# Clustered attention ahead of two dense layers: tiles are transposed two steps behind the scores in place of three, and a head's value products start one block sooner

### What does this kernel compute?

```
q_assign = argmax(q_n . c_n);  k_assign = argmax(k_n . c_n)
mask   = q_assign[..., :, None] == k_assign[..., None, :]
scores = where(mask, scale * q @ k.T, -1e9)
attn   = exp(scores - max(scores));  attn = attn / (sum(attn) + 1e-9)
x = attn @ v                                  # to (1536, 512)
x = softplus(x @ moe_w_in) @ moe_w_out        # 512 -> 2048 -> 512
x = rational(x @ moe2_w_in) @ moe2_w_out      # 512 -> 2048 -> 512
```

### What was edited?

```diff
-VFIRST = 5
-LAG = 3
+VFIRST = 4
+LAG = 2
```

### Where does the old version spend its time?

One profiled execution on the slowest core, in us unless ns is written; L12 is line 12 of the kernel. 1 busy time (PEld: TensorE's weight loads), 2 busy tenths in 40 slices (PEclk: granted clock), 3 DMA queues, 4 the chain that ended last, 5 costly groups with the idle time before them and its releaser, 6 DMA issues.

```text
span 773.9 us, 11810 instructions
## 1 busy us (share of the span) xinstructions
PE 762.8 (99%) x3789; PEld 597.1 (77%) x3789; DVE 516.4 (67%) x880; ACT 459.9 (59%) x826; POOL 260.4 (34%) x270
## 2 busy tenths in 40 slices
PE   7999999999999999999999999999999999999997
PEld 4777677777766888888888888888888888888886
DVE  6888888898765533343334444698777877787775
ACT  4888887888865232333233323376666666666663
POOL 1655655555554930000001444442222222222222
PEclk9999999999999999999999999999999999999999
DMA  8756746755512310000000332200000100010001
GB/s 217 186 123 165 190 104 167 190 148 125 137 38 69 113 38 0 1 1 0 1 1 27 95 95 94 82 15 0 1 1 0 55 1 0 1 54 0 0 0 54
DMA packets 24401, 50.17 MB, mean 65 GB/s; under 512 B 3920, under 2 KB 5968, under 8 KB 24368
## 3 DMA queue, kind: packets, MB, share of 16 engines
q1 hardware_dynamic: 24368, 49.76, 24.5%
HBM read 26.25 MB, written 3.15 MB: 38 GB/s over the span
## 4 chain that ended last, share of the span: by engine, by line
PE 97%; DVE 2%; DMA 0%; ACT 0%; issue 0%; POOL 0%; DVEq 0%; ACTq 0%
PE bank_s L1176 34%; PE bank_o L1083 17%; PE bank_t L1083 17%; PE bank_o L1056 9%; PE bank_t L1038 9%; PE bank_s L1014 8%; PE bank_o L990 1%; DVE neg_max L752 1%; PE bank_o L998 0%; PE bank_o L1007 0%; PE bank_s L1083 0%; DVE probsT L772 0%; DVE stage L947 0%; DMA cen_sb<-in_cen 0%; PE bank_s L1154 0%; PE bank_t L965 0%
## 5 line engine op out<-in xcount | busy, mean ns | idle before, releaser
L460 POOL TENSOR_TENSOR g_lo<-el_q,g_hi 128x512 fp32r<-128x512 f32 x48 | 62.5, 1302 | 198.9 <-ACT g_hi L654 198.9
L395 POOL TENSOR_SCALAR probs<-probs,row_inv 128x768 f32<-128x768 f32 x96 | 85.9, 908 | 86.0 <-DVE row_inv L765 86.0
L521 ACT ACTIVATE probs<-bank_s,neg_max 128x768 f32<-128x768 f32 x96 | 85.7, 899 | 5.1 <-DVE neg_max L752 4.9
L752 DVE TENSOR_REDUCE neg_max<-bank_s 128x1 f32<-128x768 f32 x96 | 87.2, 950 | 0.4 <-PE bank_s L1014 0.4
L1038 PEld LDWEIGHTS bank_t<-ident,probs 128*128 128x128 f32 x576 | 66.1, 141 | 24.3 <-POOL probs L395 12.3
L1038 PE MATMUL bank_t<-ident,probs 128*128 128x128 f32 x576 | 82.2, 278 | 1.6 <-ACT probsT L532 0.9
L440 POOL TENSOR_TENSOR win_lo<-stage,win_hi 128x512 fp32r<-128x512 f32 x16 | 21.2, 1322 | 184.4 <-DVE win_hi L879 184.4
L1014 PE MATMUL bank_s<-k_op,q_op 80*128 80x384 f32 (+1 forms) x384 | 81.1, 353 | 1.8 <-ACT probs L521 1.8
L1176 PE MATMUL bank_s<-g_hi,wout_lo 128*128 128x512 f32 x192 | 76.1, 396 | 0.0
L1083 PE MATMUL bank_o<-x_hi,win_lo 128*128 (+1 forms) x192 | 75.7, 394 | 0.0
L1176 PE MATMUL bank_s<-g_lo,wout_hi 128*128 128x512 f32 x192 | 75.6, 394 | 0.0
(11 more groups left out here) (135 smaller groups left out, 1486.7 us busy)
## 6 DMA issues: line engine op xcount, KB each, us to landing
stage<-in_w SPq DMA_DIRECT2D x32, 256.0 KB, 2.8
stage<-in_m SPq DMA_DIRECT2D x32, 256.0 KB, 2.7
k_op<-k_hi SPq DMA_DIRECT2D x32, 192.0 KB, 3.0
q_op<-q_hi SPq DMA_DIRECT2D x16, 384.0 KB, 4.4
k_op<-k_lo SPq DMA_DIRECT2D x16, 192.0 KB, 4.9
q_op<-q_lo SPq DMA_DIRECT2D x16, 192.0 KB, 4.9
v_sb<-in_v SPq DMA_DIRECT2D x16, 192.0 KB, 2.4
out<-stage SPq DMA_DIRECT2D x12, 256.0 KB, 2.2
```

Source lines behind the costliest of these rows:

```text
L395: pool.tensor_scalar(probs[:, t % 4], probs[:, t % 4], row_inv[:, t % 4:t % 4 + 1], 1.0, ALU.mult, ALU.mult).then_inc(normed, 1)
L460: pool.tensor_tensor(g_lo[:, f % NG], el_q[:, f % 4], g_hi[:, f % NG].bitcast(F32), ALU.subtract).then_inc(r_ready, 1)
L521: act.activation(probs[:, t % 4].rearrange("p (i n) -> p i n", i=2), bank_s[:, 2 * (t % 2):2 * (t % 2) + 2, 0:HALF], ACT.Exp, bias=neg_max ...
L752: dve.tensor_reduce(neg_max[:, t % 4:t % 4 + 1], bank_s[:, 2 * (t % 2):2 * (t % 2) + 2, 0:HALF], mybir.AxisListType.XY, ALU.max, negate=Tr ...
```

### How long did it take before?

| what | value |
|---|---|
| time, median of 3 runs | 776.25 us (775.72 to 776.33) |
| profiled execution, its time | 775.99 us |
| profiled execution, its span | 773.9 us |
| TensorE busy | 762.8 us, 99% of the span |
| VectorE / ScalarE / GpSimd busy | 516.4 / 459.9 / 260.4 us |
| chain that ended last, by engine | PE 97%, DVE 2% |
| granted TensorE clock, mean | 0.998 |

### What did the forecast say?

The prediction took TensorE to bound the attention. A pair loses 4 x 0.8 + 1.8 + 1.2 = 6.2 us, over some 7 of 8 pairs 44 us, so 776 + 44 = 820 us, between 800 and 834.

### Faster or slower?

New time over old: 1.068, so slower.

The changed kernel took 828.9 us (median of 4 runs, 827.9 to 829.27) against 776.26 us before on the same chip: 1.068 times as long, 95% interval 1.066 to 1.069, or 52.6 us more. The first dense product into the `bank_t` banks starts at 240.2 us in the trace before and at 292.8 us after. That is the whole 52.6 us, so all of it lies in the attention.

The account below looks back on a forecast made before the run.

Parts of the forecast that it names:

- TensorE bounds the attention and can only lose: Attention: TensorE busy through all 40 us; no engine loses work, so only about a microsecond of end idle can be won.
- A plain block grows by 0.8 us, from 4.32 to about 5.1 us: Plain attention block: first transpose waits for GpSimd's scaled tile, starting at 117.60 instead of 116.80, in every block.
- The 0.2 us allowed between the scaled tile and the transpose: Ahead of a block's first transpose: about 0.2 us for wake-up and weight load after the tile is ready at 117.40.
- The start of a pair loses 1.8 us, the block after it 1.2 us: Pair start: GpSimd splits weights before scaling, about 1.8 us; next block: VectorE's cluster search precedes the copy, estimated 1.2 us.
- A pair loses 6.2 us: Each pair in the attention: 4 x 0.8 + 1.8 + 1.2 = 6.2 us lost, over some 7 of 8 pairs.
- The sum, 820 us: Whole kernel: 44 us lost over some 7 pairs, 776 + 44 = 820 us, between 800 and 834; slower 0.94.
- The term left at zero: TensorE's clock: idle that brings it down would add to the loss; no size was given.
- The other side, a faster tail through the earlier value products: Loop settles with guard and scaling a block earlier, TensorE stays full, tail shortens: about 774 us; faster given 0.03.

### Why was the prediction right, and what it left out?

The main cause is a new wait, and it is shown. With two tiles of lag the first transpose of a block needs probabilities that GpSimd scales within that same block, and TensorE waits 36.5 us for them in all, where it had waited 0.5 us. Behind it stands a loop: second transpose, VectorE's copy of it, guard, inverse, scaling, first transpose, value products, second transpose. With VectorE's guard and inverse moved ahead of that copy, and nothing else changed, the kernel took 801.0 us in place of 828.9 us, and the wait fell to 17.9 us. With the lag back at three tiles and the value products still one block early the wait was 0.5 us again.

- *TensorE bounds the attention and can only lose.* Right. TensorE was busy for all of a 40 us stretch before and for 34.76 us of it after.
- *A plain block grows by 0.8 us, from 4.32 to about 5.1 us.* Right: 5.05 us. Of the growth 0.51 us is TensorE's wait for the scaling, as the timeline shows it ahead of the first transpose. The rest isn't in that figure: from the start of the scores to the first transpose it was 1.50 us before (119.62 to 121.12) and is 2.17 us now (139.99 to 142.16), that is 1.67 us of scores that nothing overlaps at their end, and 0.5 us of wait; and the first transpose lasts 0.81 us to the next matmul in place of 0.75 us. So in this block the wait costs about 0.23 us more than its row shows. The 0.2 us allowed between the scaled tile and the transpose had no row behind it; here it is about 0.07 us (142.09 to 142.16).
- *The start of a pair loses 1.8 us, the block after it 1.2 us.* Right, and for the reason given: GpSimd splits weights ahead of the scaling, and in the block after it VectorE's cluster search stands ahead of the copy. At one pair start the scores and the wait last 148.38 - 145.04 = 3.34 us in place of 1.50, which is 1.84 us. In the block behind it they last 154.93 - 152.36 = 2.57 us, 1.07 us more. With GpSimd's split of weights moved behind the scaling the kernel took 816.67 us.
- *A pair loses 6.2 us.* Right. From one pair's cluster scores to the next it is 33.4 to 33.5 us where the clock stays up (115.77 to 149.18, 149.18 to 182.70), and it was 27.4 us before (39.68 to 121.87 for three pairs): 6.1 us.
- *The sum, 820 us.* 9 us low, and inside the range. The term left at zero was the clock; the prediction named it only as a thing that would add. In 4 us stretches of the trace the granted clock fell at four of the seven pair starts (a dip), which costs 1.7 us each, and early in the attention (16 to 28 us) it cost 3.4 us in place of 1.7 us: 8.6 us in all. The lengths of the pairs give a little less for a dip: the two pairs from 45.79 to 115.77 us, with two dips, last 69.98 us, two without (115.77 to 182.70) 66.93 us, so 1.5 us each. With TensorE kept busy by transposes of no use at the pair starts alone the kernel took 822.78 us, and the dips there were gone. The early 1.7 us is not shown to come from the change: in the kernel with the added transposes it was gone as well, though nothing was added there.
- *The other side, a faster tail through the earlier value products.* It didn't come. From the last scores to the first dense product into `bank_t` it was 240.2 - 223.5 = 16.7 us before and is 292.8 - 274.9 = 17.9 us now, with a wait of 2.30 us for the scaling. The earlier value products by themselves, with the lag left at three, made the kernel 800.84 us, through a wait for VectorE's copy that the changed kernel doesn't have; the two constants hang together.

The account closes roughly: 36.0 us of waits more than before, 46 waits at the one block's 0.23 us more each (10.6 us), and 8.6 us of clock make 55 us, against 52.6 us measured. The shares are my sums from the rows of one trace. No kernel with all of them taken away was run, and none with the shorter lag alone.

VectorE's part is one of order alone. In the timeline of one plain block after the change, the second exponential and its row sum had ended by 140.09 us, yet the guard that needs them began at 140.75 us, behind the copy:

```profile
139.89 0.20 ACT L521 ACTIVATION_READ_ACCUMULATOR probs<-bank_s,neg_max 128x1 f32 x1
...
140.27 0.56 DVE L772 COPY probsT<-bank_t 128x384 f32<-128x384 f32 x1 [1.69 <-PE bank_t L1038]
...
140.75 0.16 DVE L759 TENSOR_SCALAR row_sum_g<-row_sum 128x2 f32<-128x2 f32 x1
```

The Trainium skill says in "PSUM — Partial Sum Buffer", section "Engine vs sequencer instructions", that the queues of ScalarE, VectorE and GpSimd are strictly first in, first out. The trace agrees: those 0.66 us are spent with the sums ready. With guard and inverse ahead of the copy the guard began at 127.96 us where the sums had ended at 127.92 us.

### What carries over to other kernels?

When a pipeline's lag is cut, follow the loop that the shorter distance closes, through every engine's program order, and compare its length with the block of the engine that sets the pace; a copy that merely stands ahead of a small operation in one engine's list is part of the loop. Count, besides the wait that a row shows, the overlap that is lost around it (0.23 us in the block read here). Where a busy TensorE gets idle time, put a price on its clock too, and not only a remark.

### What did the runs show of the hardware?

The cost of TensorE's clock is not in proportion to the idle time. Two pair starts with nearly the same wait went different ways (matmuls of TensorE after the change):

```profile
80.03 1.54 PE L1038 MATMUL bank_t<-ident,probs 128*128 128x128 f32 x6 [1.66 <-POOL probs L395]
81.49 0.85 PE L990 MATMUL bank_o<-raw_q,cen_now 128*32 128x384 f32 x1
```

```profile
148.38 0.87 PE L1038 MATMUL bank_t<-ident,probs 128*128 128x128 f32 x6 [1.69 <-POOL probs L395]
149.18 0.51 PE L990 MATMUL bank_o<-raw_q,cen_now 128*32 128x384 f32 x1
```

After 1.66 us of idle six transposes take 1.54 us and a cluster product 0.85 us; after 1.69 us they take 0.87 and 0.51 us. The slow ones ran at the lower of the two levels, 1.2 GHz (granted clock 0.50 from 80.5 to 83 us), and the others at 2.4 GHz (1.00 from 148.5 to 151 us). The Trainium skill, "TensorE: Matmul & The Clock Gate", section "What's actually happening", has the clock at the lower level by default and raised by activity. That TensorE, kept busy by added transposes at the pair starts, showed no dip there agrees with it (822.78 against 828.9 us).

A longer wait, behind the last scores, went both ways too. In the changed kernel no dip followed it; in the kernel with the added transposes, which had none at that place, one did:

```profile
283.16 0.87 PE L1038 MATMUL bank_t<-ident,probs 128*128 128x128 f32 x6 [2.30 <-POOL probs L395]
```

```profile
276.13 1.54 PE L1038 MATMUL bank_t<-ident,probs 128*128 128x128 f32 x6 [2.30 <-POOL probs L395]
```

Why the clock fell after one wait and not after another like it is left open.
